# Attention and two MLPs on one core: keys for states a unit sooner, another order of loads, another VectorE order in unit 4, and one more product per unit in units 1 to 3

**Profile.** The page is one execution under the profiler, slowest core; times in us unless marked ns, Lnnn a source line. Parts: engine busy times, 40 slices in busy tenths (PEclk is TensorE's granted clock), DMA queues, the critical chain, the costliest instruction groups (busy, mean ns, idle before and its releaser), DMA issues.

```text
span 684.6 us, 14484 instructions
## 1 busy us (share of the span) xinstructions
PE 667.7 (98%) x5749; PEld 570.5 (83%) x5749; DVE 324.7 (47%) x652; ACT 175.9 (26%) x310; POOL 196.3 (29%) x246
## 2 busy tenths in 40 slices
PE   7689999999999999999999999999999999999997
PEld 5588999999988888888888888888888887888886
DVE  6868687775221323333231513232655455645454
ACT  3231111111331112411112311214432234323231
POOL 7997675763340002600003500005400004300000
PEclk9999999999999999999999999999999999999999
DMA  8775555451540000310001400002300002001001
GB/s 248 194 257 177 179 148 150 120 147 36 191 133 1 0 0 23 125 36 0 0 0 46 138 0 0 0 0 73 111 1 0 0 0 92 1 0 46 30 16 46
DMA packets 26255, 47.33 MB, mean 69 GB/s; under 512 B 4145, under 2 KB 15586, under 8 KB 26082
## 3 DMA queue, kind: packets, MB, share of 16 engines
q1 hardware_dynamic: 25970, 46.30, 22.1%
q10 hardware_dynamic: 240, 0.39, 0.2%
HBM read 43.12 MB, written 2.38 MB: 66 GB/s over the span
## 4 chain that ended last, share of the span: by engine, by line
PE 88%; POOL 4%; issue 2%; DVE 2%; DMA 2%; ACT 1%; SPq 0%; POOLq 0%; DVEq 0%
PE psW L898 10%; PE psW L899 10%; PE psW L900 10%; PE psYH L899 8%; PE psYH L900 8%; PE psYH L898 8%; PE psAB L899 6%; PE psAB L900 6%; PE psAB L898 6%; PE psH L899 4%; PE psH L900 4%; PE psH L898 4%; POOL w_lo L443 2%; PE psAB L934 2%; PE psYH L968 1%
## 5 line engine op out<-in xcount | busy, mean ns | idle before, releaser
L443 POOL TENSOR_TENSOR w_lo<-raw,w_hi 128x768 fp32r<-128x768 f32 x48 | 90.3, 1896 | 349.3 <-ACT w_hi L783 349.3
L898 PE MATMUL psW<-h_hi,w_hi 128*128 128x512 f32 (+1 forms) x384 | 136.6, 356 | 0.5 <-DVE h_lo L751 0.4
L900 PE MATMUL psW<-h_hi,w_lo 128*128 128x512 f32 (+1 forms) x384 | 134.1, 349 | 0.0
L899 PE MATMUL psW<-h_lo,w_hi 128*128 128x512 f32 (+1 forms) x384 | 134.1, 349 | 0.0
L898 PEld LDWEIGHTS psW<-h_hi,w_hi 128*128 128x128 f32 x384 | 72.5, 189 | 12.6 <-issue 0.9
L900 PEld LDWEIGHTS psW<-h_hi,w_lo 128*128 128x128 f32 x384 | 72.6, 189 | 9.3
L899 PEld LDWEIGHTS psW<-h_lo,w_hi 128*128 128x128 f32 x384 | 72.6, 189 | 9.2
L708 DVE SCALAR_TENSOR_TENSOR h_lo<-psAB,h_hi 128x512 fp32r<-128x512 f32 x36 | 24.9, 692 | 101.3 <-ACT h_hi L805 101.3
L900 PE MATMUL psAB<-x,w_lo 128*128 x180 | 70.0, 389 | 0.0
L898 PE MATMUL psAB<-x,w_hi 128*128 x180 | 70.0, 389 | 0.0
L899 PE MATMUL psAB<-x,w_hi 128*128 x180 | 70.0, 389 | 0.0
(11 more groups left out here) (127 smaller groups left out, 1089.2 us busy)
## 6 DMA issues: line engine op xcount, KB each, us to landing
raw<-in_w_units SPq DMA_DIRECT2D x48, 384.0 KB, 3.0
arena<-in_rows SPq DMA_DIRECT2D x19, 288.0 KB, 2.9
arena<-in_v_l SPq DMA_DIRECT2D x20, 240.0 KB, 3.6
arena<-p_scratch SPq DMA_DIRECT2D x1, 2304.0 KB, 10.1
out<-acc SPq DMA_DIRECT2D x9, 256.0 KB, 2.1
arena<-in_k_t SPq DMA_DIRECT2D x20, 112.0 KB, 2.3
arena<-in_r_t SPq DMA_DIRECT2D x20, 112.0 KB, 3.1
arena<-in_rows SPq DMA_DIRECT2D x38, 48.0 KB, 3.0
```

The source lines that it names most:

```text
L443: nc.gpsimd.tensor_tensor(w_lo[:, f, :], raw[:, f % RAW, :], w_hi[:, f, :].bitcast(F32), ALU.subtract).then_inc(w_done, 1)
L898: pe.matmul(o, a_hi, b_hi, start=start, stop=False, skip_group_check=True)
L899: pe.matmul(o, a_hi, b_lo, start=False, stop=False, skip_group_check=True)
L900: return pe.matmul(o, a_lo, b_hi, start=False, stop=stop, skip_group_check=True)
```

**Timings so far.**

- time, median of 3: 686.47 us (683.86 to 686.89)
- profiled execution, its own time: 686.53 us
- its span in the trace: 684.6 us
- TensorE matmul busy: 667.7 us (98%)
- VectorE, ScalarE, GpSimd busy: 324.7, 175.9, 196.3 us
- TensorE busy in 0 to 20 and in 20 to 40 us: 15.01 and 14.98 us
- TensorE busy in 40 to 60, 60 to 80, 80 to 100 us: 18.80, 19.08, 20.00 us
- GpSimd busy in 20 to 40 and in 40 to 60 us: 18.88 and 19.57 us
- SyncE's queue at L338 waiting for GpSimd's L477, 20 to 80 us: 14.6 us in 5 waits, the longest 5.4 us
- granted TensorE clock in every stretch: 1.00

**Task.**

```python
def _attn_ref(r, k, v, w, u):                 # B, H, S, D = 2, 8, 768, 48
    state = np.zeros((B, H, D, D))
    for t in range(S):
        kt, vt, rt = k[:, :, t], v[:, :, t], r[:, :, t]
        cur = np.einsum('bhd,bhe->bhde', u[None] * kt, vt)
        y[:, :, t] = np.einsum('bhd,bhde->bhe', rt, state + cur)
        state = w[None, :, :, None] * state + np.einsum('bhd,bhe->bhde', kt, vt)
    return y

def _moe_ref(x, domain_probs, w1, w2):        # N, D, E, F = 1536, 384, 4, 1024
    p = domain_probs / (domain_probs.sum(-1, keepdims=True) + 1e-09)
    for e in range(E):
        h = np.maximum(x @ w1[e], 0.0)
        out += p[:, e:e + 1] * (h @ w2[e])
    return out

def _moe2_ref(x, w_in, w_out):                # 384 -> 2048 -> 384
    h = x @ w_in
    g = np.where(h > 0.0, h, np.exp(np.minimum(h, 0.0)) - 1.0)
    return g @ w_out
# output = moe2(moe(tokens of attention))
```

**Change tried.** Four things differ. GpSimd makes the keys for the states of unit v+1 right behind the values of unit v, ahead of the weight splits and of the products of unit v+1. SyncE's loads for units 5 to 8 are put in another order relative to the weight slots 2 to 7, the store of the gate shares, and the broadcast into `pb0`. On VectorE the power levels 2 to 4 of unit 5 move from ahead of `mask(4)` to behind `dots(5)`, and `low_step(0)` of unit 4 comes ahead of them. TensorE makes one product of `ident` and `lmask` in units 1, 2 and 3, whose result nothing reads, with a wait ahead of it for the last reader of that bank.

```diff
@@ block.sync
             load_rk(5)
+            load_nat(5)
             sp.wait_ge(xlo_done, 2)
             move_tails(0, (0,), [0])
             load_weights(2)
             sp.wait_ge(xlo_done, 3)
             move_tails(0, (0,), [1])
-            load_nat(5)
             load_weights(3)
             load_vl(4)
+            load_rk(6)
+            load_nat(6)
             load_vl(5)
-            load_rk(EARLY)
-            after = {6: [6], 7: [7], 9: [8, 9], 10: [10, 11]}
-            for k in range(4, NU):
-                if k >= EARLY:
-                    load_nat(k)
-                    if k + 1 < NU:
-                        load_rk(k + 1)
-                    load_vl(k)
-                if k % GP == 0 and k > GP:
+            load_vl(6)
+            load_rk(7)
+            load_nat(7)
+            load_vl(7)
+            sp.wait_ge(gateT_done, 1)
+            sp.dma_start(p_scratch, gateT).then_inc(p_stored, 16)
+            load_weights(4)
+            load_weights(5)
+            load_rk(8)
+            load_weights(6)
+            load_weights(7)
+            sp.wait_ge(p_stored, 16)
+            sp.wait_ge(o_mm, 2 * EARLY)
+            sp.dma_start(pb0[:, :], p_scratch[0:TOK // P, :].rearrange(
+                "(o r) t -> o (r t)", o=1).broadcast_to([P, TOK])).then_inc(pb0_in, 16)
+            for k in range(8, NU):
+                load_nat(k)
+                if k + 1 < NU:
+                    load_rk(k + 1)
+                load_vl(k)
+                if k % GP == 0:
                     move_tail(k // GP - 1)
-                for f in after.get(k, []):
-                    load_weights(f)
-                if k == 4:
-                    sp.wait_ge(gateT_done, 1)
-                    sp.dma_start(p_scratch, gateT).then_inc(p_stored, 16)
-                    load_weights(4)
-                    load_weights(5)
-                if k == 7:
-                    sp.wait_ge(p_stored, 16)
-                    sp.wait_ge(o_mm, 2 * EARLY)
-                    sp.dma_start(pb0[:, :], p_scratch[0:TOK // P, :].rearrange(
-                        "(o r) t -> o (r t)", o=1).broadcast_to([P, TOK])).then_inc(pb0_in, 16)
+                if k in (9, 10):
+                    load_weights(2 * k - 10)
+                    load_weights(2 * k - 9)
@@ block.gpsimd
             keys_for_states(0)
+            wait(pool, nat_in[home(1)], 48 * loads(1))
+            keys_for_states(1)
             for v in range(1, NU):
                 products(v)
-                keys_for_states(v)
                 queries_for_states(v)
                 values(v)
+                if v + 1 < NU:
+                    wait(pool, nat_in[home(v + 1)], 48 * loads(v + 1))
+                    keys_for_states(v + 1)
                 for f in range(U8):
                     if WLO_UNIT[f] == v:
                         split(0, f)
@@ block.vector
-                level(u + 2, 2)
-            level(LAG + 1, 3)
-            level(LAG + 1, 4)
+                if u < LAG - 1:
+                    level(u + 2, 2)
             for u in range(LAG, KS):
...
                     mask(u)
                     states(u)
+                if u == LAG:
+                    low_step(j)
+                    dots(u + 1)
+                    for l in range(2, NL):
+                        level(u + 1, l)
+                    levels(u + 2)
+                    low_step(j + 1)
+                    continue
@@ block.tensor
+            def keep_warm(n):
+
+                pe.wait_ge(lmask_got, 16)
+                pe.matmul(psH2[1][:, 0:n], ident[:, :], lmask[:, 0:n], start=True, stop=True)
+
...
+                    if 0 < u < LAG:
+                        if u == 1:
+                            pe.wait_ge(un_done, 2)
+                        elif u == 2:
+                            pe.wait_ge(gateT_done, 1)
+                        keep_warm(LW)
                     output(u)
```

**Forecast.** TensorE bounds the kernel from about 66 us; slot 6's 2.7 us delay, after the keys' gain, leaves 1.6 us lost there, plus 0.4 us of useless products: 2 us slower, 688.5 us, range 685.0 to 691.5.

**Effect.** Change in run time: +1.0%.

The changed kernel takes 693.31 us (median of four runs, 690.16 to 694.52) beside 685.93 us for the kernel before: 1.0105 times as long, 95% interval 1.0063 to 1.0146. The profiled executions span 691.2 and 684.6 us. The kernel is slower beyond the interval, but by less than the 2% from which on an outcome is called slower: it falls under "the same", which had a chance of 0.60. The time lies outside the range, which ended at 691.5 us.

What follows compares the result with a forecast made beforehand.

Steps and rivals of the forecast that it cites:

- TensorE bounds the kernel from about 66 us on: Whole kernel: TensorE hardly idles from about 66 us, so the change is worth the shift of that moment.
- the sum: Up to about 66 us: 1.6 us lost on balance plus 0.4 us for useless products, 2 us slower.
- slot 6 is asked for too late: Unit 6: slot 6, issued behind r and k, lands at 48.9, delays ScalarE's copy; update 2.7 us late.
- slot 4 lands some 2 us later, hidden behind the rest: Weight slot 4's load: lands some 2 us later, hidden behind slot 6's delay, so nothing was charged.
- The gains: Updates at 51.62 and 66.21: earlier keys remove waits of 1.20 and 0.92 us, at most 2.1 us; some 1.5 more in unit 4.
- The 1.5 us expected in unit 4: Unit 4: keys made a unit sooner were to take away some 1.5 us more.
- the shadow of slot 6: Unit 4: VectorE's new order holds its subtraction back 1 to 2 us, hidden under the delay from slot 6.
- The useless products: TensorE, units 1 to 3: about 0.5 us a unit, mostly falling into gaps; counted at 0.4 us.

**Why the prediction was wrong.**

**The main cause.** The new order of SyncE's loads makes the kernel slower. Put alone into the kernel before, it takes 1.0091 times as long (1.0058 to 1.0123), like the full change with 1.0105 (1.0063 to 1.0146). With weight slot 4 requested earlier, and slots 6 and 7 ahead of the keys of unit 8, and all else of the change kept, the ratio is 1.0004 (0.9983 to 1.0024). The way of the loss: ScalarE works in program order, and in it the casts of slots 4 and 6 stand ahead of the copies that free units 4 and 5 for TensorE. In the changed kernel these casts wait 5.16 and 2.18 us for their loads, and TensorE then waits 2.25 and 0.86 us for the copies. Behind the first wait the granted clock is 0.53 for 3.6 us. Below, "update" is the state update on TensorE, one in each unit, whose start is compared from kernel to kernel.

**That TensorE bounds the kernel from about 66 us on, so that only the delay until then counts: right in the main.** The loss at unit 22's update is 6.5 us, of the spans 6.6 us, and 5.4 us stand already at unit 5's update. Another 2.5 us came in units 9 to 13, though, which the sum took for free of waits; the first part was the rows of unit 10, landing 6.74 us after their issue behind two weight slots (at most 5.5 us before). Why the rest came was not tested.

**That slot 6 is asked for too late, stalls ScalarE and through it unit 6: right as a mechanism, and one of two causes.** The prediction had slot 6 issued at about 44.9 and landed at 48.9, with unit 6's update 2.7 us late. With slot 4 alone asked for sooner this is what happens: issue at 44.48, cast at 48.19, TensorE waiting 2.97 us, update at 54.83 for 51.62 (3.2 us late), and a ratio of 1.0035 (1.0018 to 1.0052). In the changed kernel itself the issue came at 47.44, because the late slot 4 had also held GpSimd's split and the line that frees the keys' buffer (46.60 instead of 44.14), but TensorE was late by then and waited only 0.86 us for it.

**That slot 4 lands some 2 us later, hidden behind the rest: this is the step that failed.** It was cast at 41.49 instead of 37.00, 4.5 us late: 3.3 us from the issue (36.36 instead of 33.04), as the loads for units 6 and 7 now stand ahead of it, and 1.2 us from a landing of 5.1 instead of 4.0 us. What made the landing longer is not shown; the DMA engines moved 244 GB/s in that time and 276 before. Nothing hid the late slot. ScalarE copies unit 4 before unit 5, so the late copy of unit 4 struck first and by itself. With slots 6 and 7 ahead of the keys of unit 8 and slot 4 left late the kernel still takes 1.0038 (1.0021 to 1.0055) as long, TensorE waiting 2.89 us in unit 5.

**The clock: a term missing from the sum.** A wait was charged as a wait alone. Behind the wait of 2.25 us, which followed one of 1.18 us, the granted clock is 0.53 from 43.20 to 46.80, near 1.2 GHz, where it was 1.00 before; products of 256 columns start 0.21 us apart and not 0.12, which for 17 of them costs 1.6 us. Behind waits of 2.97 and 2.89 us, in the two kernels with only one slot moved, it is 0.59 and 0.70 in the next 3.6 us. The Trainium skill (TensorE: Matmul & The Clock Gate, "HAM oscillation — how this bites in real kernels") says that a wait for data lets TensorE fall back to half its clock, so that the work behind the wait starts slow. The trace of the changed kernel agrees, with 0.21 beside 0.12 us. The page's way of pricing it, half of the time spent at the lower clock, would make about 1.8 us of 3.6 us, an estimate; the 1.6 us counted from the products are used here.

The late slots are not all there is to the clock. In the changed kernel without the useless products one wait of 2.33 us left it at 1.00 and the next of 2.33 us was followed by 0.59. With slots 4, 6 and 7 all asked for sooner, and no wait of ScalarE for them, it is 0.50 from 30.92 to 33.83 us, behind idle times of 0.85 and 1.03 us, and the kernel is still as fast as before. Over whole executions the mean granted clock was 0.990 to 0.998 in the four of the changed kernel and 0.994 to 1.000 in 31 of the kernel before. So the 1.6 us hold for the profiled execution; how much of the 7.4 us of the medians is the clock stays open.

**The gains: right in size for the keys, too hopeful for unit 4.** GpSimd makes the keys a unit sooner, and the waits of 1.20 and 0.92 us for them are gone, as forecast: with slots 4, 6 and 7 asked for sooner units 5 and 6 update 6.73 us apart (8.02 before) and units 7 and 8 6.84 us (7.84 before), 2.3 us together beside 2.1 forecast. Units 6 and 7, though, are 7.52 us apart for 6.75, as TensorE waits 0.54 us for the copy of unit 6, which on VectorE stands behind a wait of 2.32 us for GpSimd's products. The 1.5 us expected in unit 4 did not last. Its update no longer waits, for 0.93 us, for keys, but unit 5's scores then wait 1.18 us for power levels that VectorE now makes behind `dots(5)`, which itself waits for GpSimd. The prediction put this under the shadow of slot 6; with the slots in time it is still there, 0.89 us, and units 4 and 5 update 9.07 us apart for 7.42 before. So keys and VectorE's order give and take about the same. With the three slots in time the rest of the change is worth nothing that the interval shows; with the whole old order of loads it costs 1.9 us, a ratio of 1.0024 (1.0005 to 1.0043).

**The useless products**, one a unit in units 1 to 3, were counted at 0.4 us. Without them the changed kernel takes 1.0077 times the time before (1.0054 to 1.0100): they do not make the loss, and their own price is not resolved.

**The sum** was 2 us, and 7.4 us were measured. The direction was right and the size was not. The terms of unit 5 in the profiled changed kernel are most of the gap: the updates of units 4 and 5 are 12.97 us apart for 7.42 before, 5.5 us more, of which 1.2 us is the wait for the levels, 2.3 us the wait for unit 4's copy and 1.6 us the clock; 0.4 us is left over.

Whether the two late slots add up or more than add is only suggested: with only slots 6 and 7 late the kernel loses 0.35%, with only slot 4 late 0.38%, with all of them late 1.05%, but the last interval begins at 0.63%, under the sum of the first two.

**What to carry to other kernels.**

When loads are put in another order, follow every load that moved back, not the one that moved the most: for each, write down the new issue time, the consumer in program order, and what stands behind that consumer; the first late one strikes first. A cast of weights ahead of a copy that the bottleneck engine waits for makes a load of weights that only a later unit uses part of this unit's critical path (5.16 us of ScalarE's idling became a 2.25 us wait of TensorE). The Trainium skill (DMA: Bandwidth & Descriptors, "Rules for kernel authors") advises issuing a DMA early and waiting for it late; this case adds which one: the loads for two units, moved ahead of a weight slot, took 3.3 us from that slot. To price a stall of TensorE, give the clock behind it a term of its own, with a range from nothing (behind 2.33 us) to what it cost here, 1.6 us on 2.25.

**What the runs showed of the hardware that was not expected.**

The length of an idle time does not tell by itself whether the clock falls. A wait of 2.25 us was followed by a granted clock of 0.53 over 3.6 us, and idle times of 0.85 and 1.03 us, 0.4 us of work apart, by 0.50 over 2.9 us; but one of 2.33 us was followed by 1.00, and so were those of 1.51, 1.20 and 0.92 us in the kernel before. Each of these is one case in one profile. At the start of the kernel the profile's clock cannot be taken at its word: in the changed kernel it reads 1.00 from 9 to 13 us, while 40 products of 64 columns take 1.35 us at 9.23 and 0.81 us at 38.87.

The time from issue to landing of one weight slot of 384 KB was between 3.3 and 5.6 us for the six slots that the changed kernel loads from 24 to 48 us (median 4.3), so an issue time alone does not fix the arrival to better than a microsecond.
